# Turning an expert's gathered rows on VectorE in 32x32 blocks instead of on TensorE

### What does this kernel compute?

```python
def _moe2_ref(x, w_gate, w1, w2):          # x 3072x512, w_gate 512x8, w1 8x512x1024, w2 8x1024x512
    cap = N // E
    logits = x @ w_gate
    order = np.argsort(-logits.flatten())
    for idx in order:                      # greedy: best (token, expert) pairs first, cap tokens per expert
        tok, e = (int(idx) // E, int(idx) % E)
        if assigned[tok] >= 0 or counts[e] >= cap:
            continue
        assigned[tok] = e
        counts[e] += 1
    for e in range(E):
        mask = assigned == e
        h = np.maximum(x[mask] @ w1[e], 0.0)
        out[mask] = h @ w2[e]
```

### What does the change do?

The rows of experts 1 to 7 are turned by VectorE. One call of `dve.transpose` turns 32x32 blocks: it reads 32 partitions of x2 (tokens) and writes 32 partitions of a new SBUF tile xg_turned (features), twelve blocks a call. Sixteen calls make one expert's tile, four at f = 3, six at f = 4 and six at f = 5 of the expert before. At f = 6 ScalarE copies the tile to xg_hi in two halves of two feature tiles each, and VectorE subtracts them into xg_lo, now from SBUF. TensorE waits for one half of xg_lo before feature tiles 0 and 2 of its first up product. The gather of p+1 waits for the turned rows of p. xg_turned lies over SBUF that the routing had used.

```diff
-TURNS_AT = 36
+BANDS = P // 32
+TURNS_AT = {3: range(0, 4), 4: range(4, 10), 5: range(10, 16)}
+SPLIT_AT = EF - 2
...
+        xg_turned = region(C + 24 * KB, 8 * KB)("xg_turned", [P, DT, CAP])
...
-        turn_ps = bank[3:6]
...
     # GpSimd, gather(p)
-                    pool.wait_ge(turn_done, CT * (p - 1))
+                    pool.wait_ge(rows_turned, p - 1)
...
     # ScalarE
-            def tokens(p, j):
-                act.wait_ge(turn_done, CT * (p - 1) + j + 1)
-                act.activation(xg_hi[p % 2][:, :, j * P:(j + 1) * P], by_pair(turn_ps[j][:, :]), ACT.Copy).then_inc(xg_hi_done, 1)
+            def tokens(p, half):
+                ts = slice(half * DT // 2, (half + 1) * DT // 2)
+                act.wait_ge(rows_turned, p)
+                act.activation(xg_hi[p % 2][:, ts, :], xg_turned[:, ts, :], ACT.Copy).then_inc(xg_hi_done, 1)
...
-                        if f >= EF - CT:
-                            tokens(p + 1, f - (EF - CT))
+                        if f == SPLIT_AT:
+                            for half in range(2):
+                                tokens(p + 1, half)
...
     # TensorE
-            def turn_tokens(p, j):
-                pe.wait_ge(gathered[j], 16 * (p + 1))
-                if p > 1:
-                    pe.wait_ge(xg_lo_done, CT * (p - 2) + j + 1)
-                for d in range(DT):
-                    last = pe.transpose(turn_ps[j][:, d * P:(d + 1) * P], xg[j][:, d * P:(d + 1) * P], ident)
-                last.then_inc(turn_done, 1)
...
-                if p:
-                    pe.wait_ge(xg_lo_done, CT * p)
-                for u_, (what, f, t) in enumerate(UNITS if p + 1 < EXPERTS else LAST_UNITS):
-                    if p + 1 < EXPERTS and u_ == TURNS_AT:
-                        for j in range(CT):
-                            turn_tokens(p + 1, j)
+                for what, f, t in UNITS if p + 1 < EXPERTS else LAST_UNITS:
                     if what == "up":
+                        if p and f == 0 and t % (DT // 2) == 0:
+                            pe.wait_ge(xg_lo_done, 2 * (p - 1) + t // (DT // 2) + 1)
...
     # VectorE
-            def tokens(p, j):
-                dve.wait_ge(xg_hi_done, CT * (p - 1) + j + 1)
-                dve.tensor_tensor(xg_lo[p % 2][:, :, j * P:(j + 1) * P], by_pair(turn_ps[j][:, :]),
-                                  xg_hi[p % 2][:, :, j * P:(j + 1) * P].bitcast(F32), ALU.subtract).then_inc(xg_lo_done, 1)
+            def turn(p, n):
+
+                to, of = divmod(n, BANDS)
+                if n == 0:
+                    for j in range(CT):
+                        dve.wait_ge(gathered[j], 16 * (p + 1))
+                rows = x2[32 * of:32 * (of + 1), 0:CT, :].rearrange("p j (t b c) -> p b j t c", b=BANDS, c=32)[:, to, :, :, :]
+                turned = xg_turned[32 * to:32 * (to + 1), :, :].rearrange("p t (j b c) -> p b j t c", b=BANDS, c=32)[:, of, :, :, :]
+                last = dve.transpose(turned, rows)
+                if n == BANDS * BANDS - 1:
+                    last.then_inc(rows_turned, 1)
+
+            def tokens(p, half):
+                ts = slice(half * DT // 2, (half + 1) * DT // 2)
+                dve.wait_ge(xg_hi_done, 2 * (p - 1) + half + 1)
+                dve.tensor_tensor(xg_lo[p % 2][:, ts, :], xg_turned[:, ts, :],
+                                  xg_hi[p % 2][:, ts, :].bitcast(F32), ALU.subtract).then_inc(xg_lo_done, 1)
...
-                        if f >= EF - CT:
-                            tokens(p + 1, f - (EF - CT))
+                        for n in TURNS_AT.get(f, ()):
+                            turn(p + 1, n)
+                        if f == SPLIT_AT:
+                            for half in range(2):
+                                tokens(p + 1, half)
```

More of the change, by code:

```diff
@@ L361, in program @@
         third_hi_done, third_lo_done = sem("third_hi_done"), sem("third_lo_done")
-        turn_done, xg_hi_done, xg_lo_done = sem("turn_done"), sem("xg_hi_done"), sem("xg_lo_done")
+        rows_turned, xg_hi_done, xg_lo_done = sem("rows_turned"), sem("xg_hi_done"), sem("xg_lo_done")
         e_up_done, e_hi_done, e_lo_done, e_down_done = sem("e_up_done"), sem("e_hi_done"), sem("e_lo_done"), sem("e_down_done")
```

### Where does the old version spend its time?

One profiled execution on the slowest core, in us unless ns is written; L12 is line 12 of the kernel. 1 busy time (PEld: TensorE's weight loads), 2 busy tenths in 40 slices (PEclk: granted clock), 3 DMA queues, 4 the chain that ended last, 5 costly groups with the idle time before them and its releaser, 6 DMA issues.

```text
span 926.3 us, 18516 instructions
## 1 busy us (share of the span) xinstructions
PE 919.4 (99%) x7449; PEld 749.2 (81%) x7449; DVE 516.3 (56%) x1218; ACT 295.9 (32%) x557; POOL 225.4 (24%) x216
## 2 busy tenths in 40 slices
PE   8999999999999999999999999999999999999998
PEld 6777877777877777777777777778998998998997
DVE  6775666555655466467676765773534434434420
ACT  3543344434444352010101010101443534534521
POOL 5232322222221000001110111001443553553621
PEclk9999999999999999999999999999999999999999
DMA  9986666656764478667676767284635635635500
GB/s 334 334 312 238 252 244 218 239 210 236 262 229 182 182 250 326 241 208 226 215 237 195 241 208 229 82 267 152 232 117 180 204 119 178 204 121 175 182 35 34
DMA packets 81317, 192.93 MB, mean 208 GB/s; under 512 B 8880, under 2 KB 17584, under 8 KB 81232
## 3 DMA queue, kind: packets, MB, share of 16 engines
q1 hardware_dynamic: 77200, 178.98, 57.0%
q0 software_dynamic: 3840, 12.59, 4.1%
q10 hardware_dynamic: 192, 0.19, 0.1%
HBM read 128.54 MB, written 63.18 MB: 207 GB/s over the span
## 4 chain that ended last, share of the span: by engine, by line
PE 99%; DVE 1%; issue 0%; POOLq 0%; POOL 0%; ACT 0%; DVEq 0%
PE bank L1203 29%; PE bank L1086 29%; PE bank L1247 14%; PE bank L1262 14%; PE bank L1011 2%; PE bank L921 1%; PE bank L879 1%; PE bank L909 1%; PE bank L1223 1%; PE bank L945 1%; PE bank L1116 1%; PE bank L884 0%; PE bank L970 0%; PE bank L981 0%; PE bank L1035 0%
## 5 line engine op out<-in xcount | busy, mean ns | idle before, releaser
L1086 PE MATMUL bank<-x,wi_hi 128*128 128x512 f32 x768 | 240.0, 394 | 0.0
L1086 PEld LDWEIGHTS bank<-x,wi_hi 128*128 128x128 f32 x768 | 141.9, 188 | 36.8 <-ACT u_sb L745 5.9
L700 POOL TENSOR_TENSOR w_lo<-w_raw,w_hi 128x512 fp32r<-128x512 f32 x72 | 93.4, 1306 | 299.9 <-ACT w_hi L818 299.8
L1086 PE MATMUL bank<-x,wi_lo 128*128 128x512 f32 x384 | 149.4, 390 | 0.0
L1333 DVE SCALAR_TENSOR_TENSOR u_sb<-u_sb,cst 128x512 f32<-128x512 f32 x96 | 80.5, 838 | 102.6 <-ACT u_sb L745 102.6
L1203 PE MATMUL bank<-wo_b,g_back 128*128 128x512 f32 x552 | 136.9, 398 | 0.0
L818 ACT ACTIVATE w_hi<-w_raw 128x512 fp32r<-128x512 f32 x128 | 76.6, 636 | 155.0 <-DMA w_raw<-in_w 154.5
L1203 PEld LDWEIGHTS bank<-wo_b,g_back 128*128 128x128 f32 x552 | 100.0, 188 | 19.2 <-issue 0.8
L745 ACT ACTIVATE u_sb<-bank 128x512 f32<-128x512 f32 x96 | 57.4, 598 | 180.7 <-PE bank L1086 144.0
L1640 DVE TENSOR_TENSOR w_lo<-w_raw,w_hi 128x512 fp32r<-128x512 f32 x56 | 60.1, 1073 | 63.1 <-ACT w_hi L818 62.6
L1635 DVE SCALAR_TENSOR_TENSOR e_lo<-bank,e_hi 128x384 fp32r<-128x384 f32 x64 | 35.4, 554 | 100.4 <-ACT e_hi L856 100.4
(11 more groups left out here) (209 smaller groups left out, 1210.5 us busy)
## 6 DMA issues: line engine op xcount, KB each, us to landing
g_rows<-g_sb SPq DMA_DIRECT2D x96, 512.0 KB, 3.1
g_back<-g_rows SPq DMA_DIRECT2D x80, 512.0 KB, 4.0
w_raw<-in_w SPq DMA_DIRECT2D x128, 256.0 KB, 3.7
x_rows<-x SPq DMA_DIRECT2D x25, 256.0 KB, 4.7
g_back<-g_rows SPq DMA_DIRECT2D x16, 384.0 KB, 4.6
kT<-in_k_turned SPq DMA_DIRECT2D x22, 256.0 KB, 4.4
qT<-in_q_turned SPq DMA_DIRECT2D x22, 256.0 KB, 4.7
vin<-in_v SPq DMA_DIRECT2D x22, 256.0 KB, 3.8
```

Of the source, the lines that this page charges most:

```text
L700: pool.tensor_tensor(low, w_raw[:, (p * E_PIECES + n) % RAW, :], high.bitcast(F32), ALU.subtract).then_inc(w1_lo_done, 1)
L1086: last = pe.matmul(up[i % 2][:, :], w[:, t, fs], x[:, half, t, :], start=(n_ == 0), stop=(n_ == len(products) - 1))
```

### How long did it take before?

| | before |
|---|---|
| time, median of 3 runs | 928.77 us (928.58 to 929.39) |
| span of the profiled execution | 926.3 us |
| TensorE matmul busy | 919.4 us (99%) |
| VectorE busy | 516.3 us (56%) |
| ScalarE busy | 295.9 us (32%) |
| GpSimd busy | 225.4 us (24%) |
| TensorE share of the chain that ended last | 99% |
| experts 0 to 7 on TensorE (first and last product of line 1247 start) | 646.0 to 915.6 us |
| VectorE busy in 660 to 720 us, in 720 to 780 us | 23.85 us, 25.98 us |
| TensorE granted clock, every 60 us window from 420 to 900 us | 1.00 |

### What did the forecast say?

The prediction took TensorE to bound the kernel throughout, busy 919.4 of 926.3 us. Removing the transposes saved 7 x 1.24 = 8.7 us with no VectorE delay expected, giving 920.0 us, range 918.8 to 926.0.

### Faster or slower?

New time over old: 1.0076, so slower.

The changed kernel takes 936.08 us (median of 4 runs, 934.5 to 936.84) beside 928.87 us for the kernel before (median of 4 as well). The ratio is 1.0076, with a 95% interval of 1.0064 to 1.0088: 0.76% slower, where 0.9% faster was forecast.

What follows compares the result with a forecast made beforehand.

Steps and rivals of the forecast that it cites:

- TensorE's saving: Twelve transposes leave TensorE's path in each of stages 0 to 6: 7 x 1.24 = 8.7 us saved, nothing added.
- The price of a turn: On VectorE, sixteen turns per expert, estimated at 0.56 us each from the 128x384 e_lo row, 9.0 us.
- The strongest case against the forecast: VectorE turns take 1.0 us: 42 us more against 8.7 saved, about 962 us; slower by over 0.2% given 0.10.
- The room on VectorE: From e_lo of f=3 to f=7, 18.8 us of work in 16.7 us: 2.1 us late, 3.0 us spare.
- It fits, with 0.9 us left: VectorE's e_lo of f=7 still meets TensorE's need with 0.9 us left, enough for a turn of 0.62 us.
- The gathered rows: Gathered rows land 3.3 to 6.3 us after their issue, early in the expert, long before f=3.

### Why was the prediction wrong?

**What set the time.** A stage is TensorE's time for one expert; the rows are turned in stages 0 to 6. VectorE came late with its last e_lo in six of these seven. In those it idles 5.05 to 6.26 us at f=3 for a weight piece, the sixteen turns stand behind that wait, and e_lo of f=7 is ready 1.8 to 2.8 us after TensorE could use it. This costs 2.0 to 3.0 us a stage, more than the 1.30 us that the missing block saves. It is shown by the change of order alone: with the turns put ahead of the w_lo subtraction that waits, and nothing else changed, the kernel took 920.5 us instead of 936.08. With GpSimd's order changed alone, so that its splits and with them the weights come earlier, it took 919.49 us.

**TensorE's saving: right.** The block of transposes was put at 1.24 us, 8.7 us in seven stages. Stage 0 went from 34.72 to 33.42 us, and with the block put back as unread work into the version with GpSimd's new order the time rose by 9.4 us, from 919.49 to 928.88. Part of the little more is the restart behind the block: in the kernel before, the first product after it started 0.26 us ahead of the next, where 0.17 us is the rule.

**The price of a turn: right.** 0.56 us was taken from another operation with as many elements, and 0.558 to 0.576 us were measured. The strongest case against the forecast, a turn of 1.0 us, did not come about; the kernel was slower with turns at the expected price. The Trainium skill, VectorE: DVE Perf Modes, section "The three transpose paths", says that VectorE turns 32x32 blocks only. Its section "Rules for kernel authors" recommends TensorE for 128x128 where the result may go to PSUM. In this trace a call read one band of 32 partitions and wrote another, and it took sixteen of them: 16 x 0.57 = 9.1 us of VectorE for what TensorE did in 1.3 us. That alone need not have mattered; with the orders changed it did not.

**The room on VectorE: the step that failed.** The prediction had 18.8 us of work from e_lo of f=3 to e_lo of f=7 in the 16.7 us between them, a delay of 2.1 us, 3.0 us spare and so 0.9 us left. It took its rows from the first expert's stage, at f=0, 6 and 7, and let them stand for f=3 and for all seven stages. In stage 0 the fit held: TensorE did not wait for e_lo there. VectorE's w_lo of f=3 and GpSimd's first splits in stage 0, which began at 645.79:

```profile
658.06 1.37 DVE L1646 TENSOR_TENSOR w_lo<-w_raw,w_hi 128x512 fp32r<-128x512 f32 x1 [0.48 <-ACT w_hi L820]
```

```profile
651.43 4.26 POOL L702 TENSOR_TENSOR w_lo<-w_raw,w_hi 128x512 fp32r<-128x512 f32 x3
```

There GpSimd has no scatter ahead of its splits and reaches the first 5.6 us into the stage. In the other six it issues six indirect DMAs before it and reaches it after 11.0 us, the weights of f=3 come late, and VectorE idles. In stage 1 the way from the start of e_lo of f=3 (690.38) to the start of e_lo of f=7 (712.45) took 22.1 us: 15.8 of work, less than the 18.8 reckoned because w_lo mostly took 0.7 us and not 1.37, and 6.26 of idle time that the sum had as zero. That is a delay of 5.4 us instead of 2.1, with 2.8 us spare. The kernel before showed it in the same stage, with 6.01 us of idle time before the same w_lo. An idle stretch was counted as room, when by the program's order it lay ahead of the turns.

**The size of the room.** With both orders changed, so without that idle time, there was room for 20 turns in a stage and not for 28: 919.92 and 950.98 us. "It fits, with 0.9 us left" was thus right in kind for VectorE's load, and in size a little low: with 16 turns e_lo of f=7 was ready 1.85 us before its time. The work of a stage fits into VectorE's time; in the changed kernel it stood in the wrong order.

**The gathered rows.** The prediction had the gathered rows landing early in the expert, long before f=3, and that was not true either. With the turns put ahead of the w_lo subtraction they had to wait 2.03 us at f=3 for the rows in stage 1. With the gather put behind the scatters and three of the splits the wait was 6.50 us and the kernel took 944.38 us.

### What carries over to other kernels?

Before work is moved to an engine that is half idle, look in every kind of stage at where the idle time lies in the order of its program, and what ends it: time spent waiting at an instruction is room only for what stands ahead of it. Read the first, a middle and the last stage, as the first often lacks what the others drag along. Where new work stands behind a wait for late data, try it ahead of the wait, or hasten the data (here GpSimd's six indirect DMAs stood before the split that freed the weight ring). Both cost nothing here, and either turned 0.8% slower into 0.9% faster.

### What did the runs show of the hardware?

A VectorE subtraction of two SBUF inputs of 128x512 took 0.69 us alone, 1.37 us beside one of GpSimd's subtractions, and 4.75 us beside a run of three (3.79 us on GpSimd, in the kernel whose gather is issued a stage early, 919.77 us):

```profile
686.97 4.75 DVE L1649 TENSOR_TENSOR w_lo<-w_raw,w_hi 128x512 fp32r<-128x512 f32 x1 [0.26 <-ACT w_hi L823]
```

```profile
687.37 3.79 POOL L702 TENSOR_TENSOR w_lo<-w_raw,w_hi 128x512 fp32r<-128x512 f32 x3
```

The two engines' subtractions ran one after the other, whichever came first. Of VectorE's w_lo in the experts' stages of the kernel before and of the changed kernel, 60 overlap one of GpSimd's in the trace. In 51 of them VectorE's ends 0.55 to 0.66 us after GpSimd's, about its own whole length. In the other nine VectorE's ends first, and GpSimd's 1.14 to 1.22 us after it. GpSimd's spans are rough, but the two groups are clear of each other. The turns, with one input, kept to 558 to 576 ns in all 112 cases of the changed kernel, 40 of which overlap a subtraction of GpSimd. The Trainium skill, GPSIMD Engine Reference, section "1. Specifications", says that GpSimd shares its SBUF interfaces with VectorE and contends with instructions with two SBUF inputs; the trace agrees, and adds the size: the subtraction beside the run of three lost 4.06 us, the whole of their 3.79 and a little more.

TensorE's clock fell after waits of 3.6 to 3.9 us. In the kernel with the turns one f later (961.36 us), TensorE waited so long for e_lo of f=7 in each of the stages 1 to 6, and at each of them the granted clock fell to half. TensorE's timeline in stage 1, and then the granted clock in stretches of 1 us:

```profile
713.38 0.40 PE L1255 MATMUL bank<-w_hi,e_lo 128*128 128x512 f32 x1
717.63 0.47 PE L1255 MATMUL bank<-w_hi,e_hi 128*128 128x512 f32 x1 [3.84 <-DVE e_lo L1641]
...
718.51 0.63 PE L1255 MATMUL bank<-w_hi,e_hi 128*128 128x512 f32 x1
718.94 0.63 PE L1255 MATMUL bank<-w_lo,e_hi 128*128 128x512 f32 x1
```

```profile
717.00:718.00 1.00, 0.37 (x2) 0.36 (x3) 1.00 (x3) 0.30 (x1) 1.00 (x1) 1.00 0.00 0
718.00:719.00 1.00, 1.00 (x5) 0.76 (x4) 0.70 (x1) 0.00 (x0) 0.15 (x1) 0.63 0.00 0
719.00:720.00 1.00, 1.00 (x4) 0.81 (x3) 0.00 (x0) 0.00 (x0) 0.00 (x0) 0.50 0.58 178
```

In each line the clock is the value after the five engines' busy times: 1.00, 0.63, 0.50. The clock fell to 0.50 (1.2 of 2.4 GHz) after the products had started again, and the pitch of down products went from 0.23 to 0.43 us for some 3 us. At four of the six waits it fell while TensorE still waited, as in stage 2, where the products started again at 756.5; behind three of the six it was back only 5 to 6 us after the restart. So the wait in stage 1 cost more than its own length: e_lo of f=7 was ready at 717.48 and the next stage began at 721.07, 3.6 us later instead of 2.3. The kernel with 28 turns (950.98 us) waited up to 1.6 us at a time, the one with the gather behind three of the splits (944.38 us) up to 2.24 us, and both kept 1.00 in every stage.
